# Layer 2's first product in seven half-size products, the layer done in two halves of its inner columns

### What does this kernel compute?

```python
def _attn_ref(q, k, v):                      # q, k, v: (4, 8, 576, 64) float32
    q_d = q.reshape(B, H, Sd, factor, D).mean(axis=3)    # factor 4; k_d, v_d alike
    out_up = np.repeat(sm_attn(q_d, k_d, v_d), factor, axis=2)
    mask = np.abs(pos[:, None] - pos[None, :]) < factor
    scores = np.where(mask, scale * np.matmul(q, k.transpose(0, 1, 3, 2)), -1000000000.0)
    out_local = softmax(scores) @ v
    return out_up + out_local

def _moe_ref(x, w_in, w_out):                # x: (2304, 512), w_in: (512, 2048), w_out: (2048, 512)
    h = np.maximum(x @ w_in, 0.0)
    return h * h @ w_out

def _moe2_ref(x, w_in, w_out):               # the same shapes
    h = x @ w_in
    g = np.maximum(h, 0.0) + np.log1p(np.exp(-np.abs(h)))
    return g @ w_out

x = attention(q, k, v) laid out as (2304, 512)
return _moe2_ref(_moe_ref(x, w1_in, w1_out), w2_in, w2_out)
```

### What does the change do?

Layer 2 now takes 512 tokens at a time (four such tiles and one of 256), and two chunks of inner columns (a group of 256) at a time. For a tile of 512, `hidden_in2` is one level of Strassen's algorithm in its form with seven products and shared sums: the blocks of a 2 x 2 splitting of the inputs and of the weights (256 of the 512 inputs by 256 tokens, and by 128 inner columns) are first combined (`x2_sum`, `w2_sum`, both on GpSimd), seven products, each 2 x 3 matmuls of 256 columns, go to four PSUM banks, and VectorE puts the four blocks of the hidden values together in SBUF (`combine`; ScalarE copies the first product). The tile of 256 tokens is done by plain products. Softplus then runs over 1024 elements at a time with fewer, longer instructions. The combined weights don't fit for all inner columns, so the layer runs in two passes, each over half of the groups: the first stores its partial output in DRAM (`y2_dram`), the second loads it and adds (`output_add`). `hidden_out2` does the same matmuls as before, 512 columns wide.

```diff
...
-NT2 = 384
-TILES2 = B * S // NT2
-SUB2 = NT2 // P
+NB2 = 256
+PP = 4
+PASSES = FC // (2 * PP)
+SINGLE = B * S // (2 * NB2)
+ORDER2 = ((0, 1, SINGLE, 2, 3), (0, 1, 2, 3, SINGLE))
+TILES2 = tuple((p, t) for p in range(PASSES) for t in ORDER2[p])
+NK = len(TILES2)
+GROUPS2 = PP * NK
...
+        x2_hi, x2_raw, x2_lo = (x2_hi0, x2_hi1), (x2_raw0, x2_raw1), (x2_lo0, x2_lo1)
...
+        y2 = at("y2", x_first + 4 * KC * NT, [P, 4, DM])
...
+        P1, P26, P57, P34 = psum[6], psum[7], psum[4], psum[5]
...
         sp_ready = sem("sp_ready")
         g2h_ready = sem("g2h_ready")
...
+        def w2_sum(pool, q):
+            w = w2_raw[:, q % PP]
+            pool.wait_ge(w2_in_loaded[q % PP], 16 * (q // PP + 1))
+            nc.gpsimd.tensor_tensor(w[:, 4], w[:, 2], w[:, 3], ALU.add).then_inc(w2_summed, 1)
+            nc.gpsimd.tensor_tensor(w[:, 6], w[:, 0], w[:, 2], ALU.subtract).then_inc(w2_summed, 1)
+            pool.wait_ge(w2_summed, 4 * q + 2)
+            nc.gpsimd.tensor_tensor(w[:, 5], w[:, 4], w[:, 0], ALU.subtract).then_inc(w2_summed, 1)
+            pool.wait_ge(w2_summed, 4 * q + 3)
+            nc.gpsimd.tensor_tensor(w[:, 7], w[:, 1], w[:, 5], ALU.subtract).then_inc(w2_summed, 1)
...
+        def w2_hi_in(a, q, part):
+            if part:
+                a.wait_ge(w2_summed, 4 * q + 4)
+            else:
+                a.wait_ge(w2_in_loaded[q % PP], 16 * (q // PP + 1))
+            c = slice(4 * part, 4 * part + 4)
+            nc.scalar.activation(w2_hi[:, q % PP, c], w2_raw[:, q % PP, c], ACT.Copy).then_inc(w2_in_hi, 1)
+
+        def w2_hi_out(a, q):
+            a.wait_ge(w2_out_loaded[q % PP], 16 * (q // PP + 1))
+            nc.scalar.activation(w2_hi[:, q % PP, 8:WC], w2_raw[:, q % PP, 8:WC], ACT.Copy).then_inc(w2_out_hi, 1)
...
+        def x2_sum(pool, k):
+            x = x2_raw[k % 2]
+            n = x2_sums(k)
+            pool.wait_ge(x2_loaded[k % 2], x2_loads(k))
+            nc.gpsimd.tensor_tensor(x[:, 4], x[:, 2], x[:, 0], ALU.subtract).then_inc(x2_summed, 1)
+            pool.wait_ge(x2_summed, n + 1)
+            nc.gpsimd.tensor_tensor(x[:, 2], x[:, 3], x[:, 2], ALU.subtract).then_inc(x2_summed, 1)
+            nc.gpsimd.tensor_tensor(x[:, 5], x[:, 3], x[:, 4], ALU.subtract).then_inc(x2_summed, 1)
+            pool.wait_ge(x2_summed, n + 3)
+            nc.gpsimd.tensor_tensor(x[:, 6], x[:, 1], x[:, 5], ALU.subtract).then_inc(x2_summed, 1)
+
+        X2_PART = (slice(0, 2), slice(2, 4), slice(4, XC))
+
+        def x2_hi_part(a, k, part):
+            if part:
+                a.wait_ge(x2_summed, x2_sums(k) + 4)
+            else:
+                a.wait_ge(x2_loaded[k % 2], x2_loads(k))
+            c = X2_PART[part]
+            nc.scalar.activation(x2_hi[k % 2][:, c], x2_raw[k % 2][:, c], ACT.Copy).then_inc(x2h_ready, 1)
+
+        def x2_lo_part(dve, k, part):
+            dve.wait_ge(x2h_ready, x2_pieces(k) + part + 1)
+            if double(k):
+                dve.wait_ge(x2_summed, x2_sums(k) + 4)
+            c = X2_PART[part]
+            nc.vector.tensor_tensor(x2_lo[k % 2][:, c], x2_raw[k % 2][:, c], x2_hi[k % 2][:, c].bitcast(F32),
+                                    ALU.subtract).then_inc(x2_ready, 1)
...
-            def load_x2(i):
-                sp.dma_start(x2_raw[:], x2_dram[:, :, i * NT2:i * NT2 + NT2]).then_inc(x2_loaded, 16)
+            def x2_load(k):
+                t = 2 * NB2 * TILES2[k][1]
+                for i in range(width(k) // NB2):
+                    x = x2_raw[k % 2][:, 2 * i:2 * i + 2].rearrange("p i k t -> p (i k) t")
+                    sp.dma_start(x, x2_dram[:, :, t + NB2 * i:t + NB2 * i + NB2]).then_inc(x2_loaded[k % 2], 16)
...
+            def y2_store(k):
+                t = 2 * NB2 * TILES2[k][1]
+                to = out if TILES2[k][0] else y2_dram
+                for m in range(width(k) // P):
+                    sp.wait_ge(y2_copied, y2_blocks(k) + m + 1)
+                    sp.dma_start(to[t + m * P:t + m * P + P, :], y2[:, m]).then_inc(y2_stored, 16)
+
+            def y2_load(k):
+                t = 2 * NB2 * TILES2[k][1]
+                sp.wait_ge(y2_stored, 16 * y2_blocks(k))
+                sp.dma_start(y2[:, 0:width(k) // P],
+                             y2_dram[t:t + width(k), :].rearrange("(m p) d -> p m d", p=P)).then_inc(y2_loaded, 16)
...
-                store_y2(i)
-            sp.wait_ge(y2_stored, 16 * SUB2 * TILES2)
+            for k in range(1, NK):
+                if k + 1 < NK:
+                    sp.wait_ge(p34_ready, PP * k)
+                    x2_load(k + 1)
+                if k == FIRST2 - 1:
+                    for i in range(2):
+                        sp.wait_ge(p34_ready, PP * k + i + 1)
+                        w2_load_in(PP + i)
+                if k == FIRST2:
+                    sp.wait_ge(g2_free, PP * k - 1)
+                    w2_load_out(PP + 2)
+                y2_store(k - 1)
+                if k == FIRST2 - 1:
+                    for i in range(2):
+                        sp.wait_ge(p34_ready, PP * k + i + 3)
+                        w2_load_in(PP + i + 2)
+                        sp.wait_ge(g2_free, PP * k + i + 1)
+                        w2_load_out(PP + i)
+                if k == FIRST2:
+                    sp.wait_ge(g2_free, PP * k)
+                    w2_load_out(PP + 3)
+                if k >= FIRST2:
+                    y2_load(k)
+            y2_store(NK - 1)
+            sp.wait_ge(y2_stored, 16 * y2_blocks(NK))
...
+            x2_sum(pool, 0)
+            for q in range(PP):
+                w2_sum(pool, q)
+                w2_lo_in(pool, q, 0)
+                w2_lo_in(pool, q, 1)
+                w2_lo_out(pool, q)
+            x2_sum(pool, 1)
+            x2_sum(pool, 3)
+            x2_sum(pool, 4)
+            x2_sum(pool, 5)
+            w2_sum(pool, 4)
+            w2_lo_in(pool, 4, 0)
+            w2_sum(pool, 5)
+            w2_lo_in(pool, 4, 1)
+            w2_lo_in(pool, 5, 0)
+            w2_lo_in(pool, 5, 1)
+            w2_sum(pool, 6)
...
-                        weight_hi(a, 5 + f, 0)
-                    if T == TILES - 1 and f >= W2_LAG:
-                        weight_hi(a, f - W2_LAG, 1)
+                        weight_hi(a, 5 + f)
+                    if T == TILES - 1:
+                        if 3 <= f < 6:
+                            x2_hi_part(a, 0, f - 3)
+                        if f in (7, 10, 13):
+                            w2_hi_in(a, (f - 7) // 3, 0)
+                        if f in (8, 11, 14):
+                            w2_hi_in(a, (f - 8) // 3, 1)
+                            w2_hi_out(a, (f - 8) // 3)
                     if C < KC * B:
...
+            def softplus_parts(n):
+                w = 2 * width(n // PP)
+                a.wait_ge(h2_done, n + 1)
+                if n:
+                    a.wait_ge(log_ready, n)
+                nc.scalar.activation(sp_u[:, 0:w], h2[:, n % 2, 0:w], ACT.Abs).then_inc(abs_ready, 1)
+                a.wait_ge(abs_ready, n + 1)
+                nc.scalar.activation(sp_u[:, 0:w], sp_u[:, 0:w], ACT.Exp, scale=-1.0).then_inc(exp_ready, 1)
+                a.wait_ge(exp_ready, n + 1)
+                nc.scalar.activation(sp_t[:, 0:w], sp_u[:, 0:w], ACT.Copy, bias=1.0).then_inc(one_ready, 1)
+                a.wait_ge(one_ready, n + 1)
+                if n:
+                    a.wait_ge(sp_ready, n)
+                nc.scalar.activation(sp_ln[:, 0:w], sp_t[:, 0:w], ACT.Ln).then_inc(ln_ready, 1)
+
+            def softplus_hi(n):
+                w = 2 * width(n // PP)
+                a.wait_ge(sp_ready, n + 1)
                 if n >= 2:
-                    a.wait_ge(exp_ready, n - 1)
-                nc.scalar.activation(sp_abs[:, f % 2], h_ps[f % 2][:, 0:NT2], ACT.Abs).then_inc(abs_ready, 1)
-                a.wait_ge(abs_ready, n + 1)
+                    a.wait_ge(g2_free, n - 1)
+                else:
+                    a.wait_ge(g_free, ROOM + n)
+                nc.scalar.activation(g2_hi[n % 2][:, 0:w], h2[:, n % 2, 0:w], ACT.Copy).then_inc(g2h_ready, 1)
+
...
+            def first_term(n):
+                a.wait_ge(p1_ready, d_groups(n) + 1)
                 if n >= 2:
...
+                nc.scalar.activation(h2[:, n % 2, NB2:2 * NB2], P1[:, 0:NB2], ACT.Copy).then_inc(p1_copied, 1)
+
+            def group(n):
+                k, i = n // PP, n % PP
+                softplus_parts(n)
+                if i == 1 and 1 <= k <= FIRST2:
+                    output_copy2(k - 1)
+                if k + 1 < NK:
+                    if i == (0 if k else 1):
+                        x2_hi_part(a, k + 1, 0)
+                    if i == (1 if k else 2) and double(k + 1):
+                        x2_hi_part(a, k + 1, 1)
+                        x2_hi_part(a, k + 1, 2)
+                if n == 0:
+                    w2_hi_in(a, 3, 0)
+                    w2_hi_in(a, 3, 1)
+                    w2_hi_out(a, 3)
+                if n == 16:
```

(251 more changed lines are left out.)

289 lines of the change are left out of this document (142 added, 147 removed).

### What did one profiled run look like?

How to read it: one execution, slowest core, us unless ns; L and a number is a source line. 1 busy time by engine, 2 the same in 40 slices (tenths; PEclk the granted TensorE clock), 3 DMA queues, 4 the chain that set the end, 5 groups by cost and what they waited for, 6 DMA issues and landing times.

```text
span 906.7 us, 15100 instructions
## 1 busy us (share of the span) xinstructions
PE 895.6 (99%) x5875; PEld 837.6 (92%) x5875; DVE 608.1 (67%) x1058; ACT 440.2 (49%) x1073; POOL 331.7 (37%) x160
## 2 busy tenths in 40 slices
PE   9999899999999999999999999999999999999998
PEld 7888899999999999999999998999989999899897
DVE  4677767766765776645145977767767777677675
ACT  5557455644546445453466634434444434434433
POOL 8679978688585976856100000000000000000000
PEclk9999999999999999999999999999999999999999
DMA  9654142221414221100155400200200200200000
GB/s 313 220 192 146 44 163 85 73 83 67 151 71 137 84 71 42 45 27 1 57 153 168 117 1 1 70 1 1 70 1 0 71 1 1 70 1 1 36 1 35
DMA packets 22038, 65.15 MB, mean 72 GB/s; under 512 B 2272, under 2 KB 9440, under 8 KB 21968
## 3 DMA queue, kind: packets, MB, share of 16 engines
q1 hardware_dynamic: 21968, 64.20, 21.2%
HBM read 54.76 MB, written 9.44 MB: 71 GB/s over the span
## 4 chain that ended last, share of the span: by engine, by line
PE 94%; POOL 3%; DVE 1%; issue 1%; ACT 0%; DMA 0%; ACTq 0%; POOLq 0%; DVEq 0%
PE bank L1437 22%; PE bank L1451 22%; PE bank L665 21%; PE bank L714 21%; PE bank L290 2%; POOL prod L466 2%; PE bank L560 1%; POOL w_lo L743 1%; PE bank L608 1%; PE bank L487 1%; PE bank L633 1%; PE bank L299 0%; PE bank L377 0%; DMA qk_first<-in_qk_grp 0%; DVE w_lo L743 0%
## 5 line engine op out<-in xcount | busy, mean ns | idle before, releaser
L665 PE MATMUL bank<-x_hi,w_hi 128*128 128x288 f32 x508 | 155.1, 305 | 3.7 <-DVE g_lo L703 3.7
L466 POOL TENSOR_TENSOR prod<-sc,vt 128x1344 f32<-128x1344 f32 x42 | 134.8, 3236 | 59.1 <-DVE sc L454 50.5
L714 PE MATMUL bank<-g_hi,w_hi 128*128 128x288 f32 x512 | 151.5, 296 | 0.0
L714 PE MATMUL bank<-g_hi,w_lo 128*128 128x288 f32 x512 | 151.0, 295 | 0.0
L714 PE MATMUL bank<-g_lo,w_hi 128*128 128x288 f32 x512 | 150.9, 295 | 0.0
L703 DVE TENSOR_TENSOR g_lo<-bank,g_hi 128x288 fp32r<-128x288 f32 x128 | 58.1, 455 | 138.3 <-ACT g_hi L698 138.2
L665 PE MATMUL bank<-x_lo,w_hi 128*128 128x288 f32 x508 | 150.6, 297 | 0.0
L665 PE MATMUL bank<-x_hi,w_lo 128*128 128x288 f32 x508 | 150.5, 296 | 0.0
L1111 ACT ACTIVATE sp_abs<-bank 128x384 f32<-128x384 f32 x96 | 46.9, 489 | 194.4 <-PE bank L1437 194.3
L420 POOL TENSOR_TENSOR prod<-qt,kt 128x1344 f32<-128x1344 f32 x42 | 130.5, 3115 | 24.1 <-DVE sc L427 20.5
L1437 PE MATMUL bank<-x_lo,w_hi 128*128 128x384 f32 x384 | 129.9, 338 | 0.0
(11 more groups left out here) (110 smaller groups left out, 1632.9 us busy)
## 6 DMA issues: line engine op xcount, KB each, us to landing
w_raw<-in_w SPq DMA_DIRECT2D x32, 512.0 KB, 4.0
qk<-in_qk_grp SPq DMA_DIRECT2D x12, 576.0 KB, 4.8
kt<-in_k_loc SPq DMA_DIRECT2D x7, 960.0 KB, 4.8
vt<-in_v_loc SPq DMA_DIRECT2D x7, 960.0 KB, 4.8
vg<-in_v_grp SPq DMA_DIRECT2D x16, 320.0 KB, 3.5
x_scratch<-ys SPq DMA_DIRECT2D x32, 144.0 KB, 3.2
x_raw<-x_scratch SPq DMA_DIRECT2D x6, 768.0 KB, 4.6
out<-y SPq DMA_DIRECT2D x18, 256.0 KB, 2.0
```

Of the source, the lines that this page charges most:

```text
L466: nc.gpsimd.tensor_tensor(dst, pb, win, ALU.mult).then_inc(prod_ready[m % 2], 1)
L665: last = nc.tensor.matmul(h_ps[f % 2][:, 0:NT], w[:, f, wc], x[:, T % 2, kc], start=(kc == 0 and i == 0), stop=(kc == KC - 1 and i == 2))
L714: last = nc.tensor.matmul(y_ps[d][:, 0:NT], w[:, f, wc], g[:, f % 2], start=(f == 0 and i == 0), stop=(f == FC - 1 and i == 2))
```

### How long did it take before?

| what | value |
|---|---|
| median of the runs | 905.2 us |
| span of the profiled execution | 906.7 us |
| PE busy | 895.6 us (99%) |
| DVE busy | 608.1 us (67%) |
| ACT busy | 440.2 us (49%) |
| POOL busy | 331.7 us (37%), all before about 500 us |
| chain that ended last, PE | 94%; L1437 (first product of layer 2) 22%, L1451 (second) 22% |

### Did it help?

Run time went up by 1.6%.

The changed kernel takes 920.3 us (median of 4 runs, 919.65 to 921.6) against 905.0 us before (now the median of 4): ratio 1.0159, 95% interval 1.0136 to 1.0181. It is 15 us slower; 887 us was forecast. The profiled execution has a span of 918.5 us, that of before 906.7 us; the latter is by its span the longest of the runs of before (908.28 us), so the two spans lie closer than the medians.

A forecast was written before the change was run, and what follows sets the result against it. The prediction took TensorE's pace to bound layer 2, with the added work running beside it. From 905.2 us it took off 20.3 us of matmuls and added 2 us for entry and end: 887 us, range 881 to 899.

The forecast's parts named there:

- 0.119 us for a matmul of 256 columns: Layer 2, first product on TensorE: estimated pace of a narrow matmul, from the measured paces at 512, 384 and 288 columns.
- The sum of the matmuls: Layer 2, TensorE: 0.64 us saved in each of 32 groups, 0.3 us lost in the odd tile, net 20.3 us.
- a tile of time: Layer 2, GpSimd: its sums have a whole tile's duration to finish, running beside TensorE; no cost was added.
- 9.1 of the 10.55 us of a group: Layer 2, VectorE: work per group, including recombination, input splitting and output adds, fits within TensorE's time.
- two groups of slack in the order: Layer 2, order of work: VectorE's added work fits beside TensorE with two groups to spare.
- 1 us at the entry and 1 us at the end: Layer 2: allowance for VectorE finishing the first group before combining the second, and for the end; 2 us together.
- The other side: Layer 2: serial VectorE-ScalarE loop, 9.5 us, at 11.9 us paces all 32 groups; about 925 us; slower given 0.06.

### Why was the prediction wrong?

The main cause: GpSimd's sums and splits, which the change adds inside layer 2, stop VectorE. A VectorE pass of 1024 elements with two SBUF inputs takes 1.22 us alone and up to 3.3 us beside a GpSimd subtraction, VectorE comes late with the split inputs and the recombined values, and TensorE stands still for 27.3 us in layer 2 and then runs 7.9 us too long, for the most part at a low clock. With GpSimd's work on the second pass's weights left out (and their loads with it) the kernel took 901.2 us instead of 920.3 us; with 16 more GpSimd subtractions in a quiet stretch it took 931.3 us, with 32 memsets in their place 920.7 us.

The first of these runs shows 19 us of the 35 us. The entry of the layer makes up another 12 us (7.7 us of pauses, 3.9 us of slow stretches); that GpSimd causes them is argued from VectorE's long passes there, and borne out in part by a later variant with plain products at the entry, in which spacing GpSimd's instructions out at the entry gave 4 us. Two pauses of 0.5 and 1.9 us, ahead of the first groups of the fourth and the fifth tile, are of another kind: GpSimd had been idle for 20 and 29 us, and both were gone once TensorE waited for the split inputs part by part, with GpSimd's work unchanged. They come from the order of the work.

Point by point:

- The prediction let TensorE set the pace, with 0.119 us for a matmul of 256 columns. The matmul was right: 0.120 us by the starts. The sum of the matmuls, 20.3 us less than before, stands: between 850 and 900 us, where GpSimd was idle, TensorE had no pause.
- It gave GpSimd's sums a tile of time and counted them as free beside the rest. This is the step that failed. GpSimd's own time was no problem; its price is paid by VectorE. The costs of VectorE's passes were taken from a stretch in which GpSimd did nothing, and were used where it works for 38 of 50 us.
- It had VectorE need 9.1 of the 10.55 us of a group, with two groups of slack in the order. The 9.1 us hold with GpSimd idle: 27.0 us for the three groups between 765 and 796 us. A pass of 3.3 us in place of 1.22 us adds 2.1 us, and one such pass a group is more than the 1.45 us that were free. The slack was misread as well. Softplus values have it, but the split inputs of a tile are due at its first group. From the end of the last `hidden_in2` of the tile before, TensorE has only one `hidden_out2` to do until then (5.5 us), while VectorE has most of a recombination, a low part and a split (2.5 + 1.2 + 1.8 = 5.5 us with GpSimd idle). At the tile that begins at 796 us, with GpSimd idle, the last split ended 0.5 us ahead of TensorE's need; at the one at 648 us it came 1.9 us too late. With those waits taken part by part, and VectorE's last part moved forward, that pause was gone and the same work took 906.1 us.
- It allowed 1 us at the entry and 1 us at the end. The end was right (1.1 us). The entry had 7.7 us of pauses ahead of groups 2, 3 and 4.
- The clock had no term in the sum. After the pause of 6.3 us the granted clock was 0.50 of full speed (1.2 of 2.4 GHz) from 752 to 756 us, and four other pauses had the like: 8.9 us in all, of which slightly faster second products gave back 1 us.
- The other side that it named was a serial loop of VectorE and ScalarE: a quarter longer than the reckoned 9.5 us, it would set the pace of all 32 groups, at about 925 us. The engine was the right one, and that the time was near is luck: the loop is not too long by itself. With plain products in the same two passes and tiles TensorE waited 3.0 us in all, and with Strassen's algorithm no group between 775 and 880 us waits, though GpSimd works there for 8 us. (By its own terms the time would also have been higher: 32 x (11.9 - 10.55) = 43 us on top of 885 us, 928 us.)

The books close: 887 us, less the 2 us allowed, plus 27.3 + 7.9 us, is 920.2 us; 920.3 us was measured.

Strassen's algorithm is worth its matmuls only where its sums cost nobody else: the same frame with plain products took 901.9 us, with Strassen's algorithm everywhere 920.3 us. With plain products in the three tiles during which weights are prepared, the inputs of one tile used on both sides of the change of passes, the split inputs waited for by parts and GpSimd spaced out, it took 896.5 us, ratio 0.9891 (0.9873 to 0.9909) to the kernel before. How the last figure divides among its four parts was measured only in one order, one on top of the other: 906.1 us with the waits by parts, 902.6 us with the shared tile, 900.4 us with the plain products, 896.5 us with GpSimd spaced out.

The Trainium skill, "SBUF — State Buffer", section "Who interferes with whom", says that a VectorE instruction with two SBUF inputs contends with a GpSimd instruction that reads SBUF and not with one that only writes it, and that one with at most one SBUF input (outside its two-port modes) doesn't. This case's traces agree on all three: 1.22 us becomes 3.3 us beside subtractions, stays 1.22 us beside memsets, and the passes with a PSUM input stay at 0.69 us. The page also has it that the loser blocks for the whole instruction. That fits: a GpSimd subtraction of 1024 elements took 2.4 us beside VectorE's passes from PSUM, and a VectorE pass beside one lost 2.1 us, most of that. TensorE's clock after a pause is in the Trainium skill, "TensorE: Matmul & The Clock Gate", section "What's actually happening", which has the idle state at 1.2 GHz; the 0.50 in the rows agrees.

### What carries over to other kernels?

Here work moved to an idle GpSimd was free only where it read nothing from SBUF or where VectorE's passes beside it read at most one operand from there. Else count most of each GpSimd instruction's length against VectorE (2.1 of 2.4 us here), and space them out. Take the price of an instruction from a stretch in which the same engines are at work as will be after the change. For every buffer that changes hands, find its first reader: slack of two groups in the steady order says nothing about what is due at a tile's first group. Where pauses can't be avoided, shorter ones can be worth more than their sum says: spacing GpSimd out took 0.6 us off TensorE's waits and 4 us off the time.

### What did the hardware show that was not expected?

- A VectorE pass of 1024 float32 elements, SBUF with SBUF, took 1.22 us alone and 3.3 to 3.5 us beside back-to-back GpSimd subtractions of 1024; GpSimd's were 3.1 us each there (12.44 us for four). Four passes of each took 13.5 us together, not much less than 4 x (1.22 + 2.4) = 14.5 us for one after the other.
- GpSimd memsets of 800 elements (0.77 us each, 24.6 us in all) beside the same passes cost nothing.
- A pause of 6.3 us in TensorE cost 2.3 us more behind it: the first product of the group that followed took 7.3 us instead of 5.04 us.
